# Complex decays through a tree of products: magnitude and rotation taken apart

## The chip, the cores and the metric

The kernel runs on one core of one Trainium2 chip. The core has TensorE (PE, with its weight loads as PEld), VectorE (DVE), ScalarE (ACT), GpSimd (POOL), and SyncE (SP), which here issues the DMAs. Time is device time in microseconds. The kernel before took 2026.26 us (median of 3 runs, 2023.4 to 2030.06).

## The reference

An attention with a decaying complex state feeds a mixture of four experts and a feed-forward layer. Cut to what matters (B, H, S, D = 4, 8, 768, 48):

```python
mag = np.sqrt(a_re * a_re + a_im * a_im)
scale = np.minimum(mag, 0.999) / (mag + 1e-06)
a_re_n, a_im_n = (a_re * scale, a_im * scale)
for t in range(S):
    ar, ai = (a_re_n[:, :, t, :, None], a_im_n[:, :, t, :, None])
    new_re = ar * S_re - ai * S_im
    new_im = ar * S_im + ai * S_re
    kv = np.einsum('bhd,bhe->bhde', k[:, :, t], v[:, :, t])
    S_re, S_im = (new_re + kv, new_im)
    y[:, :, t] = np.einsum('bhd,bhde->bhe', q[:, :, t], S_re)
```

Then, on x = y as 3072 rows of 384: for each expert e, `out += p[:, e] * (relu(x @ w1[e]) @ w2[e])` with p normalised over the experts (384 to 1024 to 384); and last `leaky(out @ w_in) @ w_out` (384 to 2048 to 384, slope 0.01). Every row of q, k and the decays has its own complex decay per step and per feature, so the weight of key s for query t is the product of the decays from s + 1 to t.

## The kernel before, in words

**Attention by chunks.** A chunk is 128 steps of one batch, all eight heads: 24 chunks, six for each batch. A feature pair of heads lies on partitions 0 to 47 and 64 to 111, four such pairs side by side, so one plane of a chunk is 128 partitions x 512 elements (`WIDTH`). Inside a chunk the products of decays are made by a binary tree: `T[0]` holds the normalised decays (planes real, minus imaginary, imaginary), and `join` makes `T[l+1]` from neighbours of `T[l]`, seven levels, four DVE operations each (two products, a sum, a negation). At level l a block has 2m = 2^(l+1) steps. The queries of its second half are multiplied by the decay of the first half, the keys of its first half by the decay of the second, so that both always refer to a block's edge: `products_q` and `sum_q` (levels 0 to 6), `products_k` and `sum_k` (levels 1 to 6) do that complex product in three DVE operations of 512 elements each (L658, L659, L690 and L680, L681, L699). Before each level ACT copies the queries that are about to change into `qx` (`expand`, L444) and the unchanged half of the keys (`copy_k`), PE multiplies keys by queries (`scores`, s0 to s7, into two banks of `sc`), and DVE or ACT writes the level's scores into the matrix `A` under a mask (`merge`). After the last level PE turns the keys around (`transpose_k`), multiplies `A` by the values and the queries by the state `st` (`output`, L949), and makes the chunk's share of the state (`share`); DVE decays the state by `T[7]` and adds the share (`state`).

**Normalisation.** For the next chunk: ACT squares and takes Sqrt (L426 to L432), POOL sums (`norm_products` a, b, c), DVE takes reciprocals in two halves (L591, L593) and corrects the root by one step. POOL also makes q*k for the diagonal (`diagonal`) and clears the odd imaginary keys (`prepare`).

**Experts and feed-forward.** Rows go in eight blocks of 384 (three chunks). For each of 48 hidden slices j (32 of the experts, 16 of the feed-forward) PE makes `hps` = weights x rows (`mlp_in`, L994, nine matmuls: each factor is split into a high and a low part), ACT writes the high part of `hid`, DVE the low part (`low`, L855 for the experts, L860 after), and PE multiplies into `ops` (`mlp_out`, L1008), three steps behind (`LAG`). `hps` has two banks: in the experts' half `mlp_in` of slice j waits for the low part of slice j - 2. DVE also weighs each expert's result into `acc` (`combine`, at j = 11, 19, 27 and 32) and copies the finished block out (`rows`, at j = 3 of the next phase). The weights are split once, in 48 pieces: ACT the high part, POOL the low (`split_low`, L399), SP stores them and from then on loads them again for each block.

**Order.** `phases` runs nine phases: one with attention alone (three chunks, 27 weight pieces, nine in each chunk), seven mixed ones in which block g goes through the experts while the three chunks of block g + 1 go through attention (the first with the other 21 pieces, at even j up to 40), and one with the last block alone. In a phase j counts 48 slots, 16 for each chunk. What each engine does for attention in slot j is written by hand: `PE_AT`, `ACT_AT`, `DVE_AT`, `POOL_AT` (a "+" means: for the next chunk). In a slot PE runs `mlp_in`, its attention work, then `mlp_out`; DVE runs the low part of slice j - 1, then `rows` or `combine`, then its attention work; ACT the high part of slice j, then its list, then a weight piece. Every engine works through its list in order and waits at semaphores.

Of the kernel before, what the change touches and what calls it, by code (L numbers as in the profile page):

```python
# [5 lines left out]
ALU = mybir.AluOpType  # L6
# [23 lines left out]
RG = 3  # L30
RW = 3
# [8 lines left out]
ACT_AT = {0: ["k1"], 1: ["n1"], 2: ["x3", "n2"], 4: ["k2", "x4"], 5: ["k3", "x5"], 6: ["x6"], 7: ["k4"],  # L40
          8: ["x7", "k5"], 10: ["m6", "k6"], 11: ["m7"], 12: ["t"], 13: ["+k0", "+x1"], 14: ["y", "+v"],
          15: ["s", "+x2"]}
DVE_AT = {0: ["p1", "q1", "m0"], 1: ["r1", "a1", "m1"], 2: ["p2", "r2"], 3: ["q2", "m2", "n1"],
# [3 lines left out]
POOL_AT = {2: ["a"], 4: ["b"], 5: ["+d"], 6: ["c"], 14: ["+z"]}  # L47
# [16 lines left out]
def program(nc: bass.Bass, heads_in, values, w1, w2, w_in, w_out, probs, split, out):  # L64
    with ExitStack() as ctx:
# [3 lines left out]
        def sem(name):  # L69
# [24 lines left out]
        T = [sb(f"T{l}", [P, 2, 3, WIDTH >> l]) for l in range(LV + 1)]  # L94
        pq1, pq2, pk1, pk2 = (sb(n, [P, 2, WIDTH // 2]) for n in ("pq1", "pq2", "pk1", "pk2"))
        pt1, pt2 = (sb(n, [P, 2, WIDTH // 2]) for n in ("pt1", "pt2"))
        qx = sb("qx", [P, 2, 2, NP, 2, C // 2])
        n_mag, n_err, n_sq, n_rec, n_num = (sb(n, [P, WIDTH]) for n in
                                            ("n_mag", "n_err", "n_sq", "n_rec", "n_num"))
# [5 lines left out]
        zero = sb("zero", [P, 1])  # L105
# [13 lines left out]
        zero_p = sem("zero_p")  # L119
# [12 lines left out]
        n_pool = sem("n_pool")  # L132
        n_vec = sem("n_vec")
        k_zero = sem("k_zero")
# [5 lines left out]
        q_prod = sem("q_prod")  # L140
        k_prod = sem("k_prod")
        t_step = sem("t_step")
# [210 lines left out]
        def _(pool):  # L353
# [725 lines left out]
```

## Time and profile before

| what | value |
|---|---|
| median of 3 runs | 2026.26 us |
| the profiled execution | 2034.75 us |
| its span | 2032.8 us |
| PE busy | 1764.3 us (87%) |
| DVE busy | 1645.5 us (81%) |
| ACT busy | 719.0 us (35%) |
| POOL busy | 470.5 us (23%) |
| mean granted TensorE clock | 0.948 of full speed |

The profiled execution is the one from which all rows below come; it was 0.42% above the median of the runs. Busy time is an average over stages that differ: the phases begin (first `mlp_in` on a new block) at 243.9 us (first mixed), 499.3 (second mixed) and 1871.2 (last), so a share of the whole span says little of any of them. A busy PE is not a PE at its peak.

### The profile page before, as it was taken

Reading aid. Unit: us, or ns where it says so; the run is one execution under the profiler, and the core shown is the slowest. Engines: PE = TensorE matmul, PEld = TensorE weight load, DVE = VectorE, ACT = ScalarE, POOL = GpSimd, SP = SyncE. Lnnn points to the kernel's source line nnn. Section 1 sums busy time; section 2 is a strip of 40 time slices with the busy share of each in tenths; the row PEclk is TensorE's granted clock in tenths of the full one; section 3 lists DMA queues with packets and bytes.
Section 4 is the critical chain, followed back from the end, with each engine's and each line's share of the span. In section 5 each row is a group of like instructions: output and inputs, shape, how many; then the busy total and the mean of one; then the engine's idle time right before and its main releaser. Section 6 shows DMA issues by size and latency. Waiting matters only on the chain.

```text
span 2032.8 us, 31308 instructions
## 1 busy us (share of the span) xinstructions
PE 1764.3 (87%) x11112; PEld 1740.0 (86%) x11112; DVE 1645.5 (81%) x2611; ACT 719.0 (35%) x1382; POOL 470.5 (23%) x327
## 2 busy tenths in 40 slices
PE   1445579889899999899899999899899999899999
PEld 1445579889899899899899899898899899899999
DVE  8999998988986987978987987978987987973221
ACT  2334334343332442343342442343332443333112
POOL 3463452432220211211221311212311211200000
PEclk9666799999999999999999999999999999999999
DMA  3565488876664664655664664555664565555866
GB/s 84 161 199 170 140 288 308 263 249 211 192 205 130 202 202 161 185 179 182 189 202 134 203 202 160 172 184 179 185 197 154 187 201 163 166 170 192 265 215 226
DMA packets 154648, 389.03 MB, mean 191 GB/s; under 512 B 17024, under 2 KB 47744, under 8 KB 152192
## 3 DMA queue, kind: packets, MB, share of 16 engines
q1 hardware_dynamic: 154496, 387.04, 60.8%
q8 instruction: 91, 1.49, 0.3%
q14 instruction: 61, 0.50, 0.1%
HBM read 344.51 MB, written 42.47 MB: 190 GB/s over the span
## 4 chain that ended last, share of the span: by engine, by line
PE 49%; DVE 35%; issue 12%; ACT 1%; DVEq 0%; DMA 0%; ACTq 0%; SPq 0%
PE hps L994 18%; PE ops L1008 17%; DVE pk L681 6%; PE sc L908 5%; PE yps L949 5%; DVE pq L659 5%; DVE pq L658 4%; DVE pk L680 3%; DVE A L713 3%; DVE K L699 2%; DVE Q L690 2%; DVE hid L855 2%; DVE n_rec L593 2%; PE sc L962 1%; PE sc L923 1%
## 5 line engine op out<-in xcount | busy, mean ns | idle before, releaser
L1008 PE MATMUL ops<-wb,hid 128*128 128x384 f32 x3456 | 678.5, 341 | 4.8 <-DVE acc L810 2.0
L1008 PEld LDWEIGHTS ops<-wb,hid 128*128 128x128 f32 x3456 | 597.4, 189 | 6.2 <-issue 4.6
L994 PE MATMUL hps<-xt,wa 128*128 128x384 f32 x2304 | 459.0, 344 | 79.3 <-DVE hid L855 79.3
L994 PEld LDWEIGHTS hps<-xt,wa 128*128 128x128 f32 x2304 | 414.0, 193 | 88.8 <-issue 88.8
L908 PE MATMUL sc<-qx,K 128*128 128x128 f32 x2304 | 327.7, 303 | 117.6 <-DVE K L699 103.7
L908 PEld LDWEIGHTS sc<-qx,K 128*128 128x128 f32 x2304 | 320.4, 218 | 126.9 <-issue 126.9
L538 ACT ACTIVATE hid<-hps 128x384 fp32r<-128x384 f32 x256 | 125.7, 491 | 678.4 <-PE hps L994 676.8
L444 ACT ACTIVATE qx<-Q 64x512 f32<-64x512 f32 (+1 forms) x336 | 203.6, 606 | 307.6 <-DVE Q L690 265.7
L994 PE MATMUL hps<-x2t,wa 128*128 128x384 f32 x1152 | 217.5, 335 | 5.6 <-issue 5.4
L855 DVE SCALAR_TENSOR_TENSOR hid<-hps,hid 128x384 fp32r<-128x384 f32 x256 | 139.8, 546 | 84.1 <-ACT hid L538 84.0
L994 PEld LDWEIGHTS hps<-x2t,wa 128*128 128x128 f32 x1152 | 200.7, 188 | 7.2 <-issue 7.2
L681 DVE TENSOR_TENSOR pk<-K,T 128x512 f32<-128x512 f32 x140 | 161.0, 1150 | 0.0
L659 DVE TENSOR_TENSOR pq<-Q,T 128x512 f32<-128x512 f32 x164 | 158.8, 968 | 0.0
L658 DVE TENSOR_TENSOR pq<-Q,T 128x512 f32<-128x512 f32 x164 | 150.2, 916 | 0.5
L699 DVE TENSOR_TENSOR K<-pk 128x512 f32<-128x512 f32 x140 | 145.0, 1036 | 2.6
L690 DVE TENSOR_TENSOR Q<-pq 128x512 f32<-128x512 f32 x164 | 135.9, 829 | 13.0 <-ACT qx L444 9.2
L213 POOL TENSOR_TENSOR n_sq<-n_mag,n_err 128x512 f32<-128x512 f32 x23 | 33.2, 1442 | 477.1 <-ACT n_err L427 477.1
L541 ACT ACTIVATE hid<-hps 128x384 fp32r<-128x384 f32 x128 | 62.5, 489 | 208.5 <-issue 173.6
L399 POOL TENSOR_TENSOR w_split<-w_raw,w_split 128x768 fp32r<-128x768 f32 x48 | 99.4, 2077 | 142.2 <-ACT w_split L556 142.2
L680 DVE TENSOR_TENSOR pk<-K,T 128x512 f32<-128x512 f32 x140 | 122.0, 871 | 0.0
L860 DVE TENSOR_TENSOR hid<-act_t,hid 128x384 fp32r<-128x384 f32 x128 | 78.1, 610 | 53.9 <-ACT act_t L543 53.9
L771 DVE TENSOR_TENSOR xt<-yps,xt 128x384 fp32r<-128x384 f32 x24 | 13.4, 557 | 132.5 <-ACT xt L513 132.5
(95 smaller groups left out, 1893.6 us busy)
## 6 DMA issues: line engine op xcount, KB each, us to landing
wa<-split SPq DMA_DIRECT2D x384, 384.0 KB, 3.3
wb<-split SPq DMA_DIRECT2D x384, 384.0 KB, 4.0
split<-w_split SPq DMA_DIRECT2D x48, 768.0 KB, 4.5
ins<-heads_in SPq DMA_DIRECT2D x48, 384.0 KB, 7.8
w_raw<-w SPq DMA_DIRECT2D x64, 192.0 KB, 4.4
vd<-values SPq DMA_DIRECT2D x24, 192.0 KB, 3.8
out<-acc SPq DMA_DIRECT2D x8, 576.0 KB, 3.4
w_raw<-w_in SPq DMA_DIRECT2D x16, 192.0 KB, 5.7
```

What stands on the lines that cost most here:

```text
L444: act.activation(dst[r, 0:planes, :, hf, :].rearrange("p s a (t m) -> p (s a) t m", m=m), src[r].rearrange("p s (a t) m -> p (s a) t m", a ...
L538: act.activation(hid[:, j % RH, 0], hps[:, j % 2, 0:TB], ACT.Relu).then_inc(h_act, 1)
L658: dve.tensor_tensor(tmp[0], q, re(0), ALU.mult).then_inc(q_prod, 1)
L659: dve.tensor_tensor(tmp[1], q[:, ::-1], im(0), ALU.mult).then_inc(q_prod, 1)
L680: dve.tensor_tensor(tmp[2], k, re(1), ALU.mult).then_inc(k_prod, 1)
L681: dve.tensor_tensor(tmp[3], k[:, ::-1], im(1), ALU.mult).then_inc(k_prod, 1)
L690: dve.tensor_tensor(half(Q[:, c % 2], m, 1), tmp[0], tmp[1], ALU.add).then_inc(q_rdy, 1)
L699: dve.tensor_tensor(half(K[:, l % 2], m, 0), tmp[2], tmp[3], ALU.subtract).then_inc(k_rdy, 1)
L855: dve.scalar_tensor_tensor(h[:, 1], hps[:, j % 2, 0:TB], 0.0, h[:, 0].bitcast(F32), ALU.max, ALU.subtract).then_inc(h_lo, 1)
L908: mm = pe.matmul(sc[:, s % 2, cols], ins[:, c % 2, 1, a] if s == 1 else K[:, s % 2, pl, cols], qx[:, s % 2, pl, a].rearrange("p h t -> p ( ...
L994: mm = pe.matmul(hps[:, j % 2, 0:TB], w[:, a, k], x[:, c, k], start=(k + a + c == 0), stop=(k == KT_ - 1 and a == 1))
L1008: mm = pe.matmul(ops[:, t, 0:DM], hid[:, j % RH, a, t * C:(t + 1) * C], wb[:, j % RB, c], start=first and a + c == 0, stop=last and a == 1)
```

## The change

The normalised decay is written as a real modulus times a unit rotor. The moduli alone pass through the tree: `M[l+1]` is one real product of neighbours of `M[l]`, and a level of queries or keys is one product instead of three operations. The rotors' running product over the steps, `U`, is made on DVE in place: `up` multiplies the last rotor of each block's first half into that of its second, seven steps, `down` fills in the positions between, six steps, and `carry` first multiplies the last rotor of the chunk before into the first of this one, after POOL has brought it back to length one (`renormalise`). Queries and keys are turned once by `U` (`start_q`, `start_k`), both in the same sense, so that their real product carries the difference of the angles. The state is kept turned too, so `state` needs the real modulus `M[7]` alone.

The normalisation uses Abs_reciprocal_sqrt on ACT twice a chunk, with one correcting step on DVE, and no reciprocal on DVE; POOL's part of it goes. The product q*k for the diagonal moves from POOL to DVE (`diagonal`), the clearing of odd keys goes since all keys are complex from the start. The order lists change as shown; PE's does not.

```diff
-DVE_AT = {0: ["p1", "q1", "m0"], 1: ["r1", "a1", "m1"], 2: ["p2", "r2"], 3: ["q2", "m2", "n1"],
-          4: ["a2", "p3", "q3", "n2"], 5: ["m3", "r3", "a3", "p4", "q4"], 6: ["n3", "m4", "n4", "r4"],
-          7: ["a4", "p5", "q5", "m5"], 8: ["r5", "a5", "p6", "q6"], 9: ["r6", "+t0"], 10: ["a6", "+t1"],
-          11: ["+t2", "+t3"], 12: ["+t4", "+t5", "+t6", "+q"], 13: ["+p0", "+r0"], 14: ["y", "+q0"], 15: ["s"]}
-POOL_AT = {2: ["a"], 4: ["b"], 5: ["+d"], 6: ["c"], 14: ["+z"]}
+ACT_AT = {0: ["k1", "+n1"], 2: ["x3", "+n2"], 4: ["k2", "x4", "+n3"], 5: ["k3", "x5"], 6: ["x6", "+k0"], 7: ["k4"],
+          8: ["x7", "k5"], 10: ["m6", "k6"], 11: ["m7"], 12: ["t"], 13: ["+x1"], 14: ["y", "+v"],
+          15: ["s", "+x2"]}
+DVE_AT = {0: ["k1", "q1", "m0", "+n1"], 1: ["m1"], 2: ["q2", "+d"], 3: ["m2", "+n2"], 4: ["k2", "q3"],
+          5: ["m3", "k3", "q4", "+n3"], 6: ["m4", "+c", "+u0", "+u1"], 7: ["k4", "q5", "m5"],
+          8: ["k5", "q6", "+u2", "+u3", "+u4"], 9: ["+u5", "+u6", "+e5", "+e4", "+e3"], 10: ["k6", "+e2", "+e1"],
+          11: ["+e0", "+j"], 13: ["+q0"], 14: ["y", "+k0"], 15: ["s"]}
+RENORM_AT = 10
...
+            def renormalise(n, c):
...
+                pool.tensor_tensor(r_sq[:], last, last, ALU.mult).then_inc(unit, 1)
...
+                pool.tensor_tensor(r_one[:], r_sq[:, 0], r_sq[:, 1], ALU.add).then_inc(unit, 1)
...
+                pool.tensor_scalar(r_one[:], r_one[:], -0.5, 1.5, ALU.mult, ALU.add).then_inc(unit, 1)
...
+                pool.tensor_tensor(r_last[:], last, r_one[:].unsqueeze(1).broadcast_to([P, 2, NP]), ALU.mult)\
+                    .then_inc(unit, 1)
...
             def norm(b, c, step):
...
+                elif step == 2:
+                    act.wait_ge(n_vec, n * 9 + 2)
+                    act.activation(n_re[:], n_sp[:], ACT.Abs_reciprocal_sqrt).then_inc(n_act, 1)
+                    act.wait_ge(n_act, i + 3)
+                    act.activation(n_im[:], n_re[:], ACT.Square).then_inc(n_act, 1)
...
+                    act.activation(n_re[:], n_mag[:], ACT.Abs_reciprocal_sqrt, bias=eps[:, 0:1], scale=-1.0)\
+                        .then_inc(n_act, 1)
+                    act.wait_ge(n_act, i + 5)
+                    act.activation(n_im[:], n_re[:], ACT.Square, scale=1e-3).then_inc(n_act, 1)
+                    act.wait_ge(n_act, i + 6)
+                    act.activation(n_re[:], n_im[:], ACT.Identity, bias=neg1[:, 0:1]).then_inc(n_act, 1)
...
+                if step == 1:
+                    dve.wait_ge(n_act, n * 7 + 2)
+                    dve.tensor_tensor(n_s[:], n_re[:], n_im[:], ALU.add).then_inc(n_vec, 1)
+                    dve.wait_ge(n_vec, i + 1)
+                    dve.scalar_tensor_tensor(n_sp[:], n_s[:], TINY, n_s[:], ALU.is_lt, ALU.add).then_inc(n_vec, 1)
+                    dve.scalar_tensor_tensor(n_ar[:], n_s[:], TINY, ar, ALU.is_lt, ALU.add).then_inc(n_vec, 1)
                 elif step == 2:
...
+                    dve.tensor_tensor(n_sp[:], n_sp[:], n_im[:], ALU.mult).then_inc(n_vec, 1)
+                    dve.wait_ge(n_vec, i + 4)
+                    dve.scalar_tensor_tensor(n_g[:], n_sp[:], -3.0, n_re[:], ALU.add, ALU.mult).then_inc(n_vec, 1)
+                    dve.wait_ge(n_vec, i + 5)
+                    dve.scalar_tensor_tensor(U[:, par, 0], n_ar[:], -0.5, n_g[:], ALU.mult, ALU.mult).then_inc(n_vec, 1)
+                    dve.scalar_tensor_tensor(U[:, par, 1], ai, -0.5, n_g[:], ALU.mult, ALU.mult).then_inc(n_vec, 1)
+                    dve.scalar_tensor_tensor(n_mag[:], n_s[:], 0.5, n_g[:], ALU.mult, ALU.mult).then_inc(n_vec, 1)
+                else:
...
+                    dve.scalar_tensor_tensor(M[0][:, par], n_mag[:], -0.999, n_re[:], ALU.max, ALU.mult)\
                         .then_inc(n_vec, 1)
...
+                    join(n, c, 0)
...
+                    dve.tensor_tensor(qa[:], odd, pairs(M[0][:, par])[:, :, 1], ALU.mult).then_inc(q1_rdy, 1)
+                    dve.wait_ge(q1_rdy, n * 2 + 1)
+                    dve.tensor_tensor(q1[:], qa[:], pairs(U[:, par, 0])[:, :, 1], ALU.mult).then_inc(q1_rdy, 1)
...
+            def join(n, c, l):
...
+                dve.tensor_tensor(M[l + 1][:, c % 2], both[:, :, 0], both[:, :, 1], ALU.mult).then_inc(m_step, 1)
...
+            def turn(x, y, at, shape):
...
+                if len(shape) == 3:
...
+                    dve.tensor_tensor(out, x.unsqueeze(2).broadcast_to([P, 2, 2, size]),
+                                      y.unsqueeze(1).broadcast_to([P, 2, 2, size]), ALU.mult).then_inc(rot, 1)
...
+                    dve.tensor_tensor(out[:, 0], x[:, 0:1].broadcast_to(shape), y, ALU.mult).then_inc(rot, 1)
+                    dve.tensor_tensor(out[:, 1], x[:, 1:2].broadcast_to(shape), y, ALU.mult).then_inc(rot, 1)
...
+                dve.wait_ge(rot, at)
+                dve.tensor_tensor(y[:, 0], out[:, 0, 0], out[:, 1, 1], ALU.subtract).then_inc(rot, 1)
+                dve.tensor_tensor(y[:, 1], out[:, 0, 1], out[:, 1, 0], ALU.add).then_inc(rot, 1)
...
+            def up(n, c, l):
...
+                both = U[:, c % 2].rearrange("p s (j w) -> p s j w", w=2 * m)
+                turn(both[:, :, :, m - 1], both[:, :, :, 2 * m - 1], n * ROTS + UP_AT + 3 * l, [WIDTH // (2 * m)])
...
+            def down(n, c, l):
...
+                turn(both[:, :, :, 0:J - 1, 2 * m - 1], both[:, :, :, 1:J, m - 1],
+                     n * ROTS + DOWN_AT + 4 * (LV - 2 - l), [NP, J - 1])
...
             def start_q(n, b, c):
...
+                dve.tensor_tensor(Q[:, c % 2], U[:, c % 2], qm[:].unsqueeze(1).broadcast_to([P, 2, WIDTH]),
                                   ALU.mult).then_inc(q_rdy, 1)
...
+            def level_q(n, b, c, l):
...
+                dve.tensor_tensor(q, q, decay(c, l, 0), ALU.mult).then_inc(q_rdy, 1)
...
+            def level_k(n, b, c, l):
...
+                dve.tensor_tensor(half(K[:, l % 2], 1 << l, 0), half(K[:, (l - 1) % 2], 1 << l, 0), decay(c, l, 1),
+                                  ALU.mult).then_inc(k_rdy, 1)
```

## Rows read from the trace of the kernel before

**Rows 1.** The page: the chain that ended last, by engine

```profile
PE 49%; DVE 35%; issue 12%; ACT 1%; DVEq 0%; DMA 0%; ACTq 0%; SPq 0%
```

**Rows 2.** Stages: busy us of PE, PEld, DVE, ACT, POOL; then PEclk, DMA

```profile
0.00:243.90 243.90, 102.57 (x516) 97.60 (x517) 230.65 (x308) 83.38 (x136) 110.32 (x84) 0.73 0.52 152
243.90:499.50 255.60, 220.63 (x1367) 215.49 (x1366) 226.89 (x331) 101.39 (x191) 95.71 (x56) 0.95 0.77 259
499.50:1871.20 1371.70, 1284.70 (x8335) 1271.72 (x8334) 1149.87 (x1905) 503.07 (x990) 264.44 (x187) 0.98 0.58 180
1871.20:2032.80 161.60, 156.39 (x901) 155.22 (x900) 38.07 (x70) 31.12 (x67) 0.00 (x0) 1.00 0.73 236
```

**Rows 3.** Waits of PE, one mixed phase: line, waited for, us, times, longest

```profile
PE hps L994 <- DVE hid L855: 10.2, 4, 3.6
```

**Rows 4.** PE in order of time: prologue, then the last mixed phase

```profile
162.76 1.87 PE L949 MATMUL yps<-Q,spad 128*128 128x128 f32 x8
235.23 1.91 PE L949 MATMUL yps<-Q,spad 128*128 128x128 f32 x8
...
1787.52 1.05 PE L949 MATMUL yps<-Q,spad 128*128 128x128 f32 x8
1858.47 1.05 PE L949 MATMUL yps<-Q,spad 128*128 128x128 f32 x8
```

**Rows 5.** DVE in order of time in a mixed phase, POOL idle: start, us

```profile
932.07 0.68 DVE L658 TENSOR_TENSOR pq<-Q,T 128x512 f32<-128x512 f32 x1
932.67 0.68 DVE L659 TENSOR_TENSOR pq<-Q,T 128x512 f32<-128x512 f32 x1
933.39 0.69 DVE L690 TENSOR_TENSOR Q<-pq 128x512 f32<-128x512 f32 x1
...
937.33 0.42 DVE L615 TENSOR_TENSOR pt<-T 128x256 f32<-128x256 f32 x1
937.66 0.42 DVE L616 TENSOR_TENSOR pt<-T 128x256 f32<-128x256 f32 x1
938.12 0.42 DVE L618 TENSOR_TENSOR T<-pt 128x256 f32<-128x256 f32 x1
...
943.26 0.17 DVE L615 TENSOR_TENSOR pt<-T 128x8 f32<-128x8 f32 x1
943.35 0.16 DVE L616 TENSOR_TENSOR pt<-T 128x8 f32<-128x8 f32 x1
943.54 0.17 DVE L618 TENSOR_TENSOR T<-pt 128x8 f32<-128x8 f32 x1
```

**Rows 6.** The same for POOL and DVE in the same microseconds

```profile
923.29 1.47 POOL L229 TENSOR_TENSOR T<-ins,n_num 128x512 f32<-128x512 f32 x1
...
923.55 1.75 DVE L699 TENSOR_TENSOR K<-pk 128x512 f32<-128x512 f32 x1
925.22 1.75 DVE L658 TENSOR_TENSOR pq<-Q,T 128x512 f32<-128x512 f32 x1
```

**Rows 7.** DVE by line and shape: count, busy us, mean ns, idle

```profile
L681 DVE TENSOR_TENSOR pk<-K,T 128x512 f32<-128x512 f32 x140 | 161.0, 1150 | 0.0
...
L628 DVE TENSOR_TENSOR Q<-T,ins 128x1024 f32<-128x1024 f32 x24 | 29.4, 1225 | 0.4
...
L596 DVE SCALAR_TENSOR_TENSOR n_num<-n_err,n_mag 128x512 f32<-128x512 f32 x24 | 16.4, 682 | 0.0
```

**Rows 8.** ACT by line and shape, columns as in rows 7

```profile
L430 ACT ACTIVATE n_mag<-n_sq 128x512 f32<-128x512 f32 x24 | 15.2, 632 | 4.2 <-POOL n_sq L213 2.5 <-DVE n_sq L213 1.2
...
L430 ACT ACT_TABLE_LOAD x1 | 1.3, 1283 | 0.0
```

**Rows 9.** POOL by line and shape, columns as in rows 7

```profile
L399 POOL TENSOR_TENSOR w_split<-w_raw,w_split 128x768 fp32r<-128x768 f32 x48 | 99.4, 2077 | 142.2 <-ACT w_split L556 142.2
```

**Rows 10.** DVE in order of time at the start: start, us

```profile
12.04 1.54 DVE L213 TENSOR_TENSOR n_sq<-n_mag,n_err 128x512 f32<-128x512 f32 x1
...
37.92 0.69 DVE L658 TENSOR_TENSOR pq<-Q,T 128x512 f32<-128x512 f32 x1
```

More of the change, by code:

```diff
@@ L104, in program @@
         p_nrm = sb("p_nrm", [P, CT, E])
-        zero = sb("zero", [P, 1])
+        eps = sb("eps", [P, 1])
+        neg1 = sb("neg1", [P, 1])
         p_sum = sb("p_sum", [P, CT])
@@ new lines, in pairs, with diagonal @@
+            def pairs(ap):
+                return ap.rearrange("p (j two) -> p j two", two=2)
+            def join(n, c, l):
+                if l:
+                    dve.wait_ge(m_step, n * LV + l)
+                both = pairs(M[l][:, c % 2])
+                dve.tensor_tensor(M[l + 1][:, c % 2], both[:, :, 0], both[:, :, 1], ALU.mult).then_inc(m_step, 1)
+            def diagonal(n, b, c):
+                dve.wait_ge(in_ld[c % 2], landed(b, c))
+                dve.wait_ge(sc_done, floor((n - 1) * 8 + 1))
+                q, k = (ins[:, c % 2, i].rearrange("p a b -> p (a b)") for i in (0, 1))
+                dve.tensor_tensor(qk[:], q, k, ALU.mult).then_inc(qk_prod, 1)
@@ L683, in sum_q @@
-            def sum_q(n, b, c, l):
-                m, J, Tl, tmp, re, im = level(c, l)
-                dve.wait_ge(q_prod, n * 14 + 2 * l + 2)
+                return pairs(M[l][:, c % 2])[:, :, which].unsqueeze(1).unsqueeze(3).broadcast_to([P, 2, J, m])
+            def level_q(n, b, c, l):
+                q = half(Q[:, c % 2], 1 << l, 1)
+                dve.wait_ge(q_rdy, n * 7 + l)
+                dve.wait_ge(m_step, n * LV + l)
                 dve.wait_ge(qx_rdy, n * 14 + 2 * l + 2)
@@ L756, in attend @@
                 n = n_of(b, c)
-                if what == "q":
+                kind, at = what[0], int(what[1:] or 0)
+                if what == "q0":
                     start_q(n, b, c)
-                elif what[0] == "p":
-                    products_q(n, b, c, int(what[1]))
-                elif what[0] == "q":
-                    sum_q(n, b, c, int(what[1]))
-                elif what[0] == "r":
-                    products_k(n, b, c, int(what[1]))
-                elif what[0] == "a":
-                    sum_k(n, b, c, int(what[1]))
+                elif what == "k0":
+                    start_k(n, b, c)
+                elif kind == "q":
+                    level_q(n, b, c, at)
+                elif kind == "k":
+                    level_k(n, b, c, at)
+                elif kind == "n":
+                    norm(b, c, at)
+                elif kind == "d":
+                    diagonal(n, b, c)
+                elif kind == "c":
+                    carry(n, c)
+                elif kind == "u":
+                    up(n, c, at)
+                elif kind == "e":
+                    down(n, c, at)
+                elif kind == "j":
+                    for l in range(1, LV):
+                        join(n, c, l)
                 elif what == "y":
```

337 lines of the change are left out of this document (131 added, 206 removed).

## The prediction

> **What bounds the kernel now.** I read the chain of waits first, then busy time by stage, then the waits of PE inside a stage, then PE and DVE in order of time. The chain gives PE 49% and DVE 35% of the span [rows 1], so there are two limits, and the table by stage (busy time of each engine, granted clock, share of DMA) tells where each holds [rows 2]. In the prologue (attention only, three chunks) DVE is busy 230.7 of 243.9 us and PE 102.6, at a granted clock of 0.73: DVE is the limit. In the last phase (experts and feed-forward only, 161.6 us) the granted clock is 1.00 and PE is the limit. In between run seven mixed phases of three chunks: the first takes 255.6 us, the other six 1371.7, or 228.6 each. There PE is near its limit but not at it: in one of them it stands 10.2 us waiting for DVE's low halves of `hid` [rows 3].
>
> The floor of a mixed phase is read from the one chunk in which PE hardly waits: from the start of one output product to the next 70.95 us [rows 4]. Taking out what only that chunk lacks (one transpose group) and has (the phase's own transposes and their wait) I estimate 70.1 us a chunk and 1.6 a phase: 211.9 us. So 228.6 - 211.9 = 16.7 us a phase is all that DVE can give back there; it holds the waits and the slower clock behind each (granted 0.98 in the stage).
>
> DVE's time has two parts. Alone, a two-input operation on 512 elements starts 0.60 us after the one before, or 0.72 if it needs that one's result; on 256 elements 0.33 or 0.46; on 16 or fewer some 0.1 or 0.19 [rows 5]. While POOL runs a two-input operation, DVE's take 1.75 and follow at 1.67 us [rows 6]: each microsecond of POOL costs DVE about 0.6. POOL is busy 110.3 us in the prologue and 264.4 in the six mixed phases, 14.7 a chunk [rows 2].
>
> **The change on DVE, per chunk** (starting distances of rows 5; an estimate where a size lies between).
> - Levels. Before: 39 operations of 512 elements (seven levels of queries and six of keys, three each; six groups, the dearest [rows 7] at a mean of 1150 ns, POOL's share included), alone 39 x 0.64 = 25. After: 12 x 0.60 = 7.2.
> - Starting values. Before 1.8 (one of 1024 elements, mean 1225 ns [rows 7], one of 512). After: two of 1024 and three of 256, 3.6.
> - Tree. Before 28 operations, four a level, 7.6. After: six real products 1.4, and the seventh counted with the normalisation.
> - Rotors, new: 3 to carry the last chunk's rotor, 21 up, 24 down. The largest up step is 1024 elements and two of 256 (1.25 + 0.33 + 0.46); with the smaller ones up 6.3, down 6.2, carry 0.5: 13.0.
> - Normalisation. Before 5.4, of which two reciprocals. After: nine of 512, four of them on the result before (4 x 0.72 + 5 x 0.60 = 5.9; a scalar_tensor_tensor costs as much, 682 ns [rows 7]), and three of 256, 1.1: 7.0.
> - Diagonal product, from POOL: 0.6. Merges 4.3 and the output's low half 0.5 stay; the state update falls from 3.0 to 1.6.
>
> Sum before 47.6, after 39.2. As a check, the prologue's chunk before: 47.6 + 0.6 x some 33 us of POOL (110.3 less the constants made at the start, by three) = 67.4, and a few waits, against 72.5 measured [rows 4].
>
> **POOL.** The normalisation, the diagonal product and the clearing of K go; four operations on at most eight elements come. Left beside DVE are only the 48 weight pieces, 2.08 us each [rows 9], 27 in the prologue and 21 in the first mixed phase. In the other six phases DVE wins 0.6 x 14.7 = 8.8 a chunk on top.
>
> **ACT.** Seven small operations instead of four, some 1.7 us a chunk more; ACT is busy 503 of 1371.7 us [rows 2], so PE's time hides it. If that cover went, 24 x 1.7 = 41 us.
>
> Abs_reciprocal_sqrt takes the place of Sqrt. Before, the table for Sqrt was loaded once, 1283 ns, and 24 chunks of Sqrt between Relu and Prelu asked for no other [rows 8]. I take the same for the new function: no load in the loop. The Trainium skill, ScalarE: Activation LUTs, section Table sets: the hidden batching unit, says that each set has one expensive function and that going to another set costs a load each way, which speaks against a new function among others. By that rule the sum would be that of the third rival; the trace agrees with it as far as one load per set, and cannot show which set holds the new one.
>
> **The sum, stage by stage.**
> 1. Prologue. The serial start gets longer: from 12.04 us the first chunk's work was done at 37.92 [rows 10]; new chain 1.9 + 1.5 (ACT) + 3.2 + 2.1 (ACT) + 1.9 + 0.6 + 12.5 + 1.4 + 2.1 + 1.6 = 28.8, so 40.8, 2.9 later. Then a chunk: 39.2 + 9 pieces x 2.08 x 0.6 = 50.4, and some 6 us in which DVE stands (it waits for ACT's expansion after a chunk's start, in slot 5, and for the output product at the end, where its own work used to cover it): 56, against 72.5. First chunk with 6 or 7 pieces and PE free some 3 us before DVE: 40.8 + 53 + 56 + 53 = 203; I take 204, 40 less.
> 2. First mixed phase. DVE needs 39.2 + 11 for the experts + 21 pieces / 3 x 2.08 x 0.6 = 59 a chunk, under PE's 70, so PE sets it: 211.9 + 8 for pieces that fall on full slots = 220. The phase's DMA, 259 GB/s at a share of 0.77 [rows 2], comes to 301 GB/s and 0.89 over 220 us: it can hold PE's pace, just, and is no term of its own.
> 3. Six mixed phases. DVE 50 of 70 a chunk. Its order matters more than its sum, since in the first 32 steps PE's product j+2 waits for the low half of j. Slots that exceed PE's 3.1 or 4.9: slot 3 (acc copies 1.5, a merge, normalisation 3.2), 5 (3.7), 6 (4.4), 8 (3.3), each with 0.5 for `hid`. Followed slot by slot, DVE enters slot 6 some 3.3 us late and its low half is still some 1 us early for PE. So 213 each, 1 us left: 1278, 94 less.
> 4. Last phase unchanged: 161.6.
>
> 204 + 220 + 1278 + 162 = 1864, and 2 us outside the span: 1866 against 2034.75 of that execution. The median shown is 0.42% below it; so 1858.
>
> **Unknown costs.** The rotors lie up to 128 elements apart in memory, and no row has such steps. Nearest is the tree's product of 256, which reads every second element at 0.33 [rows 5]: no loss, and that I take. The far end is the rate beside POOL, 2.8 times [rows 6]. Below nothing I see no reason to go: the same elements move. Twice the price for rotors alone adds 13 a chunk: the mixed phases still hide most of it (63 of 70), the prologue grows by 39, full slots by some 30. That is the upper end. Lower end: the prologue without stalls (190), every phase at 211.9: 1840 + 2, in the median's terms 1833; I give it 8 us more.
>
> **Rivals.**
> - PE's waits stay. They come from the place of `hid`'s low half in DVE's order, not from DVE's sum. For: DVE is busy 1149.9 of 1371.7, so it has idle time already, and yet PE waits. Against: in exactly the microseconds before such a wait DVE's operations run at POOL's 1.75, which goes. Then 204 + 236 + 1372 + 162 + 2 = 1976, in the median's terms 1968. Chance 0.12.
> - Slower: rotors, pairs and the levels' broadcasts run at the far rate. It decides from 26 us more of DVE a chunk (76.2, the present pace, less 50). At 33 more a chunk takes 83 us: 300 + 275 + 1494 + 162 + 2 = 2233, some 2224. Against it: stepped and broadcast operands in rows 5 cost nothing. Chance 0.04.
> - Table loads: two Abs_reciprocal_sqrt a chunk with Relu in between, four loads of 1.28 us [rows 8], 24 x 5.1 = 123 us of ACT in front of the Relu that PE waits for; half of it hidden gives 1920. Chance 0.05.
>
> **How the numbers follow.** The forecast has 0.79 and gives the time, 1858. Range 1825 to 1935: it takes in the table loads and the doubled rotors, and leaves out the waits that stay (0.12), the slower case (0.04) and a little below. A change within 0.3% (6 us, what a measurement can tell) has 0.01; slower 0.04; faster 0.95.
>
> **What would show it.** Right: the first product of the mixed phases near 204 us; later phases 212 to 214 us apart, PE's wait for `hid` almost gone and clock 1.00; DVE's level operations at 0.68 us throughout outside the weight pieces; POOL near zero after the first mixed phase. Wrong: an up or down step well over its size's time in rows 5 (rotors dear), ACT_TABLE_LOAD in the loop, or PE waiting for `hid` in slots 6 to 9 as long as before.

## The result, and the profile after

The changed kernel takes 1869.92 us (median of 4 runs, 1868.99 to 1870.87); the kernel before, in the runs beside it, 2028.16 (4 runs, 2023.4 to 2031.16). The ratio is 0.9222 [0.9201, 0.9242]: faster by 158 us. The profiled execution took 1869.36 us, with a span of 1867.3.

The stages of after, in the columns of [rows 2] (start and end, length, busy time of PE, PEld, DVE, ACT and POOL, granted clock, share of DMA, GB/s):

```profile
0.00:206.20 206.20, 92.60 (x516) 88.68 (x516) 179.94 (x356) 90.10 (x148) 64.11 (x66) 0.78 0.61 180
206.20:439.00 232.80, 214.60 (x1365) 210.90 (x1364) 176.80 (x348) 106.13 (x199) 48.52 (x31) 0.96 0.84 284
439.00:1705.50 1266.50, 1257.13 (x8336) 1250.53 (x8336) 892.90 (x2018) 533.99 (x1042) 12.26 (x56) 1.00 0.63 195
1705.50:1867.30 161.80, 156.43 (x901) 155.23 (x900) 38.10 (x70) 31.13 (x67) 0.00 (x0) 1.00 0.73 236
```

Against [rows 2]: the prologue is 37.7 us shorter, the first mixed phase 22.8, the six later ones 105.2 together, and the last is as before. In the six, DVE falls from 63.9 to 49.6 us a chunk (1149.9 and 892.9 over 18) and POOL from 14.7 to 0.7; PE is busy in 1257 of 1266 us, and its clock is 1.00. So there PE is left as the limit; the kernel e4 below, with the same matmuls, shows 1.7 us a phase still to gain. The chain of waits says it too (share of the span by engine; before [rows 1]):

```profile
PE 77%; DVE 12%; issue 3%; ACT 3%; DMA 1%; DVEq 0%; SPq 0%; ACTq 0%
```

PE's three longest waits in one later phase, 650 to 862 us (line, what it waited for, us in total, times, longest). The `hid` wait of [rows 3] is gone:

```profile
PE hps L1005 <- issue: 0.6, 1, 0.6
PE ops L1019 <- DMA wb<-split: 0.6, 1, 0.6
PE hps L1005 <- ACT act_t L530: 0.5, 1, 0.5
```

In the first mixed phase it is still there, at the head of the list:

```profile
PE hps L1005 <- DVE hid L875: 7.8, 6, 3.3
PE sc L902 <- DVE st L760: 2.8, 1, 2.8
PE ops L1019 <- DVE acc L830: 2.6, 1, 2.6
PE ops L1019 <- DVE acc L826: 2.6, 1, 2.6
```

DVE of after in order of time (start, us) shows why. First in the prologue, where the first level's product starts at 43.56 us, against 37.92 in [rows 10]; then in the first mixed phase, where a product in the normalisation, 0.68 us when POOL is idle, takes 2.29 beside a weight piece on POOL (its line is shown with it); then in a later phase, where rotors and levels run alone:

```profile
43.56 0.69 DVE L708 TENSOR_TENSOR Q<-Q,M 128x512 f32<-128x512 f32 x1
...
216.83 2.30 POOL L377 TENSOR_TENSOR w_split<-w_raw,w_split 128x768 fp32r<-128x768 f32 x1 [0.88 <-ACT w_split L543]
217.39 2.29 DVE L582 SCALAR_TENSOR_TENSOR n_ar<-n_s,ins 128x512 f32<-128x512 f32 x1
...
1103.88 1.11 DVE L630 TENSOR_TENSOR pr<-U 128x512 f32<-128x512 f32 x1
...
1106.53 0.68 DVE L708 TENSOR_TENSOR Q<-Q,M 128x512 f32<-128x512 f32 x1
```

### The profile page after: what moved, and what is told of

It reads as the page before. It is cut to its first block, busy times and chain, and to the rows that moved or that the text cites. A ratio compares the mean times of both kernels' runs of the same rounds, so it can differ in the third digit from the quotient of the medians.

```text
span 1867.3 us, 30982 instructions
## 1 busy us (share of the span) xinstructions
PE 1720.8 (92%) x11112; PEld 1705.3 (91%) x11112; DVE 1287.7 (69%) x2790; ACT 761.4 (41%) x1454; POOL 124.9 (7%) x153
## 4 chain that ended last, share of the span: by engine, by line
PE 77%; DVE 12%; issue 3%; ACT 3%; DMA 1%; DVEq 0%; SPq 0%; ACTq 0%
PE hps L1005 29%; PE ops L1019 28%; PE sc L919 11%; PE yps L960 6%; DVE U L640 2%; PE sc L973 2%; DVE pr L630 2%; ACT qx L434 1%; DVE U L641 1%; DVE pr L636 1%; PE sc L934 1%; DVE hid L875 1%; DMA wb<-split 1%; DVE pr L637 1%; PE sc L902 1%
## 5 line engine op out<-in xcount | busy, mean ns | idle before, releaser
L1005 PE MATMUL hps<-xt,wa 128*128 128x384 f32 x2304 | 445.3, 337 | 7.8 <-DVE hid L875 7.8
L919 PE MATMUL sc<-qx,K 128*128 128x128 f32 x2304 | 300.2, 287 | 66.8 <-DVE K L719 46.6
L919 PEld LDWEIGHTS sc<-qx,K 128*128 128x128 f32 x2304 | 294.7, 203 | 70.1 <-issue 51.0
L434 ACT ACTIVATE qx<-Q 64x512 f32<-64x512 f32 x288 | 182.3, 633 | 57.0 <-PE sc L919 22.4
L708 DVE TENSOR_TENSOR Q<-Q,M 128x512 f32<-128x512 f32 x140 | 99.8, 713 | 148.2 <-ACT qx L434 148.2
L734 DVE COPY_PREDICATED A<-masks,sc 128x512 f32<-128x512 int32 x120 | 114.3, 953 | 4.5 <-PE sc L919 4.2
L377 POOL TENSOR_TENSOR w_split<-w_raw,w_split 128x768 fp32r<-128x768 f32 x48 | 97.9, 2043 | 271.4 <-ACT w_split L543 263.4
L640 DVE TENSOR_TENSOR U<-pr 128x4 f32<-128x4 f32 (+11 forms) x332 | 102.0, 307 | 11.4
L630 DVE TENSOR_TENSOR pr<-U 128x1024 f32<-128x1024 f32 (+6 forms) x168 | 98.0, 584 | 10.4 <-DVEq L706 4.8
L719 DVE TENSOR_TENSOR K<-K,M 128x512 f32<-128x512 f32 x140 | 95.4, 682 | 0.1
L641 DVE TENSOR_TENSOR U<-pr 128x4 f32<-128x4 f32 (+11 forms) x332 | 92.8, 280 | 0.0
L454 ACT ACTIVATE K<-K 128x512 f32<-128x512 f32 x140 | 89.1, 637 | 1.8 <-DVE K L691 0.2
```

The costliest lines, as they stand in the source:

```text
L434: act.activation(dst[r, 0:planes, :, hf, :].rearrange("p s a (t m) -> p (s a) t m", m=m), src[r].rearrange("p s (a t) m -> p (s a) t m", a ...
L630: dve.tensor_tensor(out, x.unsqueeze(2).broadcast_to([P, 2, 2, size]), y.unsqueeze(1).broadcast_to([P, 2, 2, size]), ALU.mult).then_inc(ro ...
L640: dve.tensor_tensor(y[:, 0], out[:, 0, 0], out[:, 1, 1], ALU.subtract).then_inc(rot, 1)
L641: dve.tensor_tensor(y[:, 1], out[:, 0, 1], out[:, 1, 0], ALU.add).then_inc(rot, 1)
L708: dve.tensor_tensor(q, q, decay(c, l, 0), ALU.mult).then_inc(q_rdy, 1)
L734: dve.copy_predicated(A[:].rearrange("p h (j two m) -> p h j two m", two=2, m=m)[:, :, :, 1, :], masks[:, s - 1].rearrange("p (j m) -> p j ...
```

## The experiments

My theory: two things together make the gain. POOL's work leaves, so that DVE's two-input operations run at 0.68 us and not 1.75; and the levels at one operation instead of three make the room on DVE for what POOL did. The rival: the shorter list of operations is the gain by itself, and POOL would have been in nobody's way. On record before e1 to e3 ran stood a narrower theory too: a mixed phase loses nothing as long as DVE's sum stays under PE's 70 us a chunk. All lengths of phases below are from one first `mlp_in` on a new block to the next; "later" is the mean over the six later mixed phases. Each row is one execution; those of the kernel before lie between 2023.4 and 2035.0, so a few us in the last column tell nothing.

| kernel | prologue | first mixed | later | DVE busy a chunk, later | run |
|---|---|---|---|---|---|
| before | 243.9 | 255.6 | 228.6 | 63.9 | 2034.75 |
| after | 206.2 | 232.8 | 211.1 | 49.6 | 1869.36 |
| e1: POOL's products again | 227.6 | 246.0 | 217.6 | 55.0 | 1942.52 |
| e2: levels of three | 254.7 | 271.4 | 237.2 | 65.2 | 2113.93 |
| e3: both | 275.8 | 290.5 | 257.9 | 71.8 | 2278.36 |
| e4: before, POOL narrow | 216.3 | 230.1 | 209.4 | 55.7 | 1866.74 |
| e8: before, POOL's work on DVE | 230.5 | 248.3 | 224.6 | 61.7 | 1989.81 |
| e5: weight pieces narrow | 183.4 | 215.8 | 210.9 | 49.6 | 1827.89 |
| e6: weight pieces on DVE | 210.4 | 221.8 | 211.1 | 49.6 | 1861.94 |
| e7: rotors side by side | 200.6 | 226.7 | 210.1 | 48.0 | 1851.22 |
| e10: levels of three, last third | 222.7 | 243.0 | 215.6 | 54.7 | 1922.62 |

### e1, e2, e3: each half of the change taken back in time alone

e1 gives POOL ten products of 512 elements a chunk in the slots where the old normalisation had its own; they read a constant and write to scratch.

```diff
+PAD_AT = {2: (1, 1), 4: (3, 8), 5: (1, 8), 6: (5, 9)}
...
+                pool.wait_ge(n_vec, n * 9 + after)
...
+                for _ in range(times):
...
+                    pool.tensor_tensor(pad_out[:].rearrange("p (a t) -> p a t", t=C), same, same, ALU.mult).then_inc(pad, 1)
```

e2 puts two more operations of that size on DVE in front of each level's product; e3 does both.

```diff
+                for _ in range(2):
+                    dve.tensor_tensor(lev_out[:].rearrange("p (a t) -> p a t", t=C), same, same, ALU.mult).then_inc(lev, 1)
```

> The changed kernel, with ten two-input operations of 512 elements per chunk put back on POOL (into a scratch tile), where POOL had them before. At some 1.6 us each they cost DVE 0.6 x 16 = 9.6 us a chunk. Theory (PE is the limit of a mixed phase as long as DVE's sum stays under PE's 70 us a chunk; 50 + 9.6 = 60): prologue 206 + 27 = 233 us, first mixed phase 233 to 243, later phases 211 to 214 each, in all 1900 to 1925. Rival (PE's waits before came from POOL's operations falling on the slots whose low half of hid PE waits for, whatever DVE's sum): later phases 220 or more each, in all 1960 or more.

> The changed kernel, with two more DVE operations of 512 elements (into a scratch tile) ahead of each of the 12 level products of a chunk, as many as before the change; POOL stays free. 24 x 0.72 = 17 us a chunk more on DVE, 67 of PE's 70. Theory (the sum decides): prologue 206 + 45 = 251, first mixed phase some 250, later phases 212 to 217, in all 1940 to 1970. Rival (order decides: three operations for k and q in one slot make the low half late): later phases 224 or more, in all 2010 or more.

> Both of the two before at once: POOL's ten operations and the levels of three. DVE needs 50 + 9.6 + 17 = 77 us a chunk, over PE's 70. Theory (the sum decides, and either part of the change alone would have been enough in a mixed phase): the gain is gone, later phases 228 to 238, in all 2030 to 2090. Rival (the two costs add up stage by stage): the sum of the two losses measured alone.

Measured, against after's median: 73 us more for POOL alone, 244 for the levels alone, 408 for both, which is 92 more than their sum. The theory of the sum failed in all three. It had e1's later phases at 211 to 214 us, and they took 217.6 (its rival had 220 or more); it had e2's at 212 to 217, and they took 237.2, as the rival by order said; and e3 lies above its 2030 to 2090 and above the sum of the two losses.

e1's stand-ins are lighter than what they stand for: they add 5.4 us of DVE a chunk (55.0 less 49.6), where e4 below puts the cost of POOL's old products at 8.2. So the 73 us are rather too little. The six later phases of e1, and PE's longest wait in one of them, 720 to 950 us:

```profile
473.60:1778.90 1305.30, 1264.88 (x8336) 1249.64 (x8335) 990.64 (x2019) 533.77 (x1042) 226.37 (x226) 1.00 0.61 190
```

```profile
PE hps L1023 <- DVE hid L893: 6.7, 6, 1.6
```

The wait for `hid` is back, with DVE's list unchanged. In order of time on PE it falls in the microseconds in and behind POOL's burst of five products:

```profile
717.86 5.93 POOL L384 TENSOR_TENSOR pad_out<-ident 128x512 f32<-128x512 f32 x5 [1.46 <-DVE M L612]
...
721.21 1.80 PE L1023 MATMUL hps<-xt,wa 128*128 128x384 f32 x9 [0.67 <-DVE hid L893]
...
727.96 1.80 PE L1023 MATMUL hps<-xt,wa 128*128 128x384 f32 x9 [1.59 <-DVE hid L893]
```

The later phases of e2 and of e3:

```profile
526.10:1949.60 1423.50, 1305.37 (x8336) 1277.49 (x8336) 1173.62 (x2438) 536.25 (x1042) 12.26 (x56) 0.98 0.56 174
```

```profile
566.30:2113.60 1547.30, 1342.52 (x8335) 1308.37 (x8335) 1292.43 (x2438) 538.61 (x1042) 224.15 (x226) 0.95 0.52 160
```

e2 is slower than the kernel before, though POOL is out of the way: without the cheaper levels DVE has no room for rotors and normalisation. So neither half alone is the gain of this change.

### e4, e8: the old tree, with POOL's work gone or moved

e4 is the kernel before with all POOL products of the normalisation and the diagonal on 8 of 512 columns from the second chunk on. e8 is the kernel before with these products done by DVE, in slots 2, 5 and 7, where POOL had them in 2, 4, 5 and 6; nothing is left out.

```diff
 # e4
+            w = slice(0, 8 if n else WIDTH)
...
-                eng.tensor_tensor(n_sq[:], n_mag[:], n_err[:], ALU.add).then_inc(n_pool, 1)
+                eng.tensor_tensor(n_sq[:, w], n_mag[:, w], n_err[:, w], ALU.add).then_inc(n_pool, 1)
...
 # e8
-POOL_AT = {2: ["a"], 4: ["b"], 5: ["+d"], 6: ["c"], 14: ["+z"]}
+POOL_AT = {14: ["+z"]}
+DVE_AT = {..., 2: ["A", ...], 5: [..., "B"], 7: [..., "C", "D"], ...}
```

> The kernel before, with POOL's part of the normalisation and of the diagonal cut from 512 to 8 columns (the rest of these products is left out); everything on DVE, ACT and PE stays. DVE needs 47.6 + 11 = 59 us a chunk in a mixed phase without POOL beside it. Theory (the sum decides): later phases 212 to 215 as in the changed kernel though all levels have three operations; prologue 244 - 26 = 218, first mixed phase 238, in all 1890 to 1910. Rival (the waits come from the place of the low half of hid in the order before): later phases 222 or more, in all 1950 or more.

> The kernel before, tree and levels as they were, with POOL's nine products of the normalisation and the diagonal product done by DVE in slots 2, 5 and 7; POOL keeps the clearing of K and the weight pieces. It asks whether moving that work off POOL is enough by itself. DVE then is busy some 62 us a chunk in a mixed phase (55.7 with POOL's part left out, and ten times 0.65). Theory (a mixed phase stretches once DVE's busy time passes some 57 of PE's 70 us, since the low half of hid has its place in DVE's order; 63.9 gave 228.7 before and 65.2 gave 237 with levels of three): later phases 218 to 228, prologue 230 to 240, in all 1945 to 2000. Rival (POOL beside DVE was the whole loss): later phases 209 to 213, in all 1885 to 1910.

e4, prologue and later phases:

```profile
0.00:216.30 216.30, 97.56 (x516) 92.80 (x516) 202.69 (x309) 83.08 (x136) 77.13 (x84) 0.76 0.58 172
...
446.50:1702.90 1256.40, 1252.49 (x8336) 1250.58 (x8335) 1002.35 (x1906) 501.54 (x991) 65.02 (x187) 1.00 0.63 197
```

The tree of complex products with three operations a level is as fast as the change, 1866.74 against 1869.92, once POOL is quiet: in the later phases PE is at its limit with DVE at 55.7 us a chunk, 8.2 less than the 63.9 of before. It is faster than the theory on record had it (212 to 215 a phase, 1890 to 1910 in all). e1 has nearly the same busy time on DVE, 55.0, and its phases are 8 us longer. So a sum of DVE's time alone does not tell a phase's length. That it is the place in the list which tells it, this pair does not show, since the two lists differ in more; e10 tests it. And e4 does less work. e8 does all of it, POOL's share on DVE; its later phases:

```profile
478.80:1826.60 1347.80, 1280.76 (x8336) 1270.18 (x8336) 1110.07 (x2076) 501.76 (x991) 5.69 (x17) 0.98 0.60 184
```

That is 1989.81, against 2030.61 for the kernel before beside it: 41 us of some 160, within what its theory had. This answers what the new arithmetic is for. Moving POOL's products is worth a quarter of the gain; the rest needs the levels' 27 operations fewer a chunk, which leave room for them, as e2 shows from the other side.

### e10: the same extra work where PE's deadline is looser

e2's extra operations only in the last chunk of each phase, which runs beside the feed-forward. There `mlp_in` of slice j + 2 waits for ACT's part of slice j and not for DVE's low half; the low half is needed three slots on, by `mlp_out`.

```diff
+                if c % CT == CT - 1:
+                    twice()
```

> The changed kernel, with the levels of three (17 us more on DVE) in the last of the three chunks of a phase alone, beside slots 32 to 47, where PE's product j+2 does not wait for the low half of j. With them in all chunks a phase grew by 26 us, 11 in each of the first two chunks and 4 in the last. Theory (the deadline of the low half, not the sum): later phases 212 to 217, prologue 206 + 17 = 223, in all 1900 to 1925. Rival (what DVE lacks in one chunk is paid in the next, so the sum of a phase counts): a third of 26, later phases 219 or more, in all 1940 or more.

```profile
465.70:1759.20 1293.50, 1266.70 (x8337) 1257.60 (x8336) 985.16 (x2156) 532.95 (x1042) 12.24 (x56) 0.99 0.62 191
```

A later phase is 4.5 us longer than in after; in e2, with the work in all three chunks, 26.1. A third of the work costs a sixth. In e2 itself the three thirds of a phase (from `mlp_in` of slice 0, 16 and 32) grew by 11.0, 10.9 and 4.2 us. Room on DVE does not explain that: in after it stands idle 17.5, 24.6 and 20.2 us in these thirds, and the extra work takes 15 to 16 in each. PE's longest wait between 720 and 950 us, in e2 and then in e10:

```profile
PE hps L1018 <- DVE hid L888: 11.1, 9, 1.9
```

```profile
PE sc L934 <- DVE K L734: 2.7, 1, 2.7
```

In e10 no wait for `hid` is left, only one for the keys of a level. So what binds e2 most is the first 32 steps, in which product j + 2 waits for the low half of j in DVE's list; its waits for `acc` and for the keys come behind.

The sum is not without weight either. In the first mixed phase e10 loses 10.2 us (243.0 against 232.8): beside the weight pieces DVE is busy 51.5 of the last third's 62.5 us already, and the extra work does not fit. And e1, with the same mean on DVE as e10 (55.0 and 54.7 us a chunk), loses 6.5 a phase against 4.5: the place moves the price, but this pair alone would not have shown it.

### e5, e6: the weight pieces

e5 narrows the pieces' low part on POOL to 4 of 384 columns; e6 does the whole of it on DVE, one slot after ACT's part.

```diff
 # e5
-                pool.tensor_tensor(w_split[:, j % 2, :, 1], w_raw[:, j % RW],
+                pool.tensor_tensor(w_split[:, j % 2, :, 1, 0:4], w_raw[:, j % RW, :, 0:4],
 # e6
+                    if j and piece_at(moe, j - 1) is not None:
+                        split_low(piece_at(moe, j - 1))     # dve.tensor_tensor
```

> The changed kernel, with POOL's low part of each weight piece cut from 384 to 4 columns of each half (the rest of the low parts is left out); ACT's part and all DMAs stay as they are. It asks what holds the first mixed phase at 232.8 us, 21 above the later ones. Theory (POOL's pieces beside DVE): first mixed phase 212 to 217, prologue 175 to 190, in all 1815 to 1835. Rival (the pieces' DMAs, at a share of 0.84, or ACT's part): first mixed phase 226 or more, prologue 198 or more, in all 1850 or more.

> The changed kernel, with the low part of the weight pieces on DVE, one slot after ACT's part, and none on POOL. A piece of 768 elements costs DVE some 0.8 us; on POOL it cost DVE 2.04 x 0.6 = 1.2. Theory (DVE's total decides in the prologue and near it): 0.4 x 27 = 11 us less in the prologue, 5 to 10 less in the first mixed phase, in all 1845 to 1855. Rival (DVE, in order, now waits for ACT's part and for its stores): prologue 206 or more, in all 1867 to 1890.

Prologue and first mixed phase of e5, then of e6:

```profile
0.00:183.40 183.40, 87.14 (x516) 83.40 (x516) 152.46 (x356) 89.42 (x148) 22.73 (x68) 0.84 0.66 202
183.40:399.20 215.80, 208.99 (x1366) 206.91 (x1365) 153.71 (x349) 105.62 (x199) 12.63 (x31) 0.98 0.89 307
```

```profile
0.00:210.40 210.40, 95.28 (x516) 90.50 (x517) 173.65 (x381) 89.67 (x148) 12.89 (x41) 0.77 0.61 176
210.40:432.20 221.80, 211.05 (x1365) 207.38 (x1365) 173.18 (x372) 105.58 (x199) 1.75 (x8) 0.98 0.88 298
```

The pieces beside DVE cost 17 us of the first mixed phase and 23 of the prologue. Not the DMA: in e5 its share is 0.89 and the phase is the shortest. In e6 a piece costs DVE its own time and no more, and 11 of the 17 come back; in the prologue DVE is 6.3 us less busy, and yet it is 4.2 us longer. DVE now stands waiting for ACT's copies of the queries, 19.6 us in all against 11.4 in after, and ACT waits for the store of the piece two before. ACT's wait in the prologue, in after and in e6:

```profile
ACT w_split L543 <- DMA split<-w_split: 17.0, 9, 4.0
```

```profile
ACT w_split L535 <- DMA split<-w_split: 51.0, 17, 6.3
```

So e6's time, 1861.94, lies between its theory (1845 to 1855) and its rival (1867 to 1890): the first mixed phase went the way of the one, the prologue the way of the other. e5's time and stages are as its theory had them.

### e7: the rotors on neighbouring elements

The same operations, of the same sizes, on elements side by side; the running product itself is left out.

```diff
-                turn(both[:, :, :, m - 1], both[:, :, :, 2 * m - 1], n * ROTS + UP_AT + 3 * l, [WIDTH // (2 * m)])
...
+                turn(near[:, :, 0:J], near[:, :, J:2 * J], n * ROTS + UP_AT + 3 * l, [J])
...
-                turn(both[:, :, :, 0:J - 1, 2 * m - 1], both[:, :, :, 1:J, m - 1],
+                turn(near[:, :, :, 0:J - 1], near[:, :, :, 64:63 + J],
...
```

> The changed kernel, with the rotors' up and down steps on neighbouring elements instead of elements 2 to 128 apart, as many elements and operations as before (the running product is left out). Theory (steps of four elements and more cost DVE more; the 512-element up step takes 1.07 us alone in the changed kernel, one on neighbours should take 0.68): L630 of 512 at 0.68, products of 248 at 0.42 instead of 0.60, some 2 us a chunk less, prologue 5 to 8 us shorter, mixed phases as they are, in all 1858 to 1864. Rival (the size of the operand with two broadcast planes costs it, not the step): the same durations and 1867.

DVE by line and shape over the mixed phases, 500 to 1700 us (count, busy us, mean ns, idle before); after, then e7:

```profile
L630 DVE TENSOR_TENSOR pr<-U 128x512 f32<-128x512 f32 x16 | 17.8, 1113 | 0.5
...
L636 DVE TENSOR_TENSOR pr<-U 128x248 f32<-128x248 f32 x16 | 9.7, 607 | 0.5
...
L640 DVE TENSOR_TENSOR U<-pr 128x256 f32<-128x256 f32 x16 | 6.8, 426 | 0.6
L640 DVE TENSOR_TENSOR U<-pr 128x128 f32<-128x128 f32 x16 | 6.2, 389 | 0.6
```

```profile
L630 DVE TENSOR_TENSOR pr<-U 128x512 f32<-128x512 f32 x16 | 11.1, 691 | 0.5
...
L636 DVE TENSOR_TENSOR pr<-U 128x248 f32<-128x248 f32 x16 | 6.7, 417 | 0.5
...
L640 DVE TENSOR_TENSOR U<-pr 128x256 f32<-128x256 f32 x16 | 6.8, 426 | 0.6
L640 DVE TENSOR_TENSOR U<-pr 128x128 f32<-128x128 f32 x16 | 4.7, 292 | 0.5
```

The first up step (every second element; writes of 256) costs the same either way, 426 ns. From the second on (every fourth element and wider) it costs more: 1113 against 691 ns. Together 1.6 us of DVE a chunk, and 18 us of the run: 5.6 in the prologue, 6.1 in the first mixed phase, 1 in each later one. The durations are as its theory had them; the run is shorter than its 1858 to 1864, which left the mixed phases as they were.

### b1, b3: versions that beat both

b1 moves only the first mixed phase's pieces to DVE, and for the next chunk the rotors' last two steps down and the joins behind them one slot later. b3 moves all pieces, with a third buffer for them, so that ACT's part does not wait for the store of the piece two before (`qa` then shares the space of `pr`).

```diff
-          8: ["k5", "q6", "+u2", "+u3", "+u4"], 9: ["+u5", "+u6", "+e5", "+e4", "+e3"], 10: ["k6", "+e2", "+e1"],
-          11: ["+e0", "+j"], 13: ["+q0"], 14: ["y", "+k0"], 15: ["s"]}
+          8: ["k5", "q6", "+u2", "+u3", "+u4"], 9: ["+u5", "+u6", "+e5", "+e4", "+e3"], 10: ["k6", "+e2"],
+          11: ["+e1"], 12: ["+e0", "+j"], 13: ["+q0"], 14: ["y", "+k0"], 15: ["s"]}
...
 # b3 alone
+WS = 3
...
-        w_split = sb("w_split", [P, 2, 2, 2, DM], F32R)
+        w_split = sb("w_split", [P, WS, 2, 2, DM], F32R)
```

> A candidate: the changed kernel with the 21 weight pieces of the first mixed phase on DVE (the 27 of the prologue stay on POOL), and the rotors' last steps one slot later (slot 10 without e1; e1 in 11; e0 and the joins in 12), so that the combination of an expert's result in slot 11 comes on time. Theory: prologue 206, first mixed phase 221, later phases 210, in all 1848 to 1858. Rival (the later rotors make the next chunk's start late): 1865 or more.

> A candidate: all weight pieces on DVE, three buffers for a piece instead of two, and the rotors' last steps one slot later. With two buffers DVE's pieces made the prologue 4 us longer though DVE was busy 6 us less. Theory (it waited for ACT, and ACT for the store of the piece two before): prologue 198 to 204, in all 1840 to 1852. Rival (ACT's place in its own order is what DVE waits for): prologue 208 or more, in all 1853 to 1862.

Measured, timed together with the kernel before (2030.61, median of 9): b1 1849.43 (4 runs, 1849.0 to 1852.09), ratio 0.9109 [0.9094, 0.9124]; b3 1842.52 (5 runs, 1841.35 to 1846.31), ratio 0.9071 [0.9056, 0.9085]. Both lie below the change's 0.9222 [0.9201, 0.9242]. First mixed phase of b1; prologue, first mixed and later phases of b3:

```profile
207.70:426.10 218.40, 209.63 (x1365) 206.72 (x1364) 173.00 (x369) 105.66 (x199) 6.11 (x10) 0.98 0.88 303
```

```profile
0.00:201.00 201.00, 92.88 (x516) 88.96 (x517) 173.69 (x381) 89.32 (x148) 12.93 (x41) 0.79 0.61 185
201.00:421.20 220.20, 210.59 (x1365) 207.17 (x1364) 172.95 (x371) 105.68 (x199) 1.75 (x8) 0.97 0.88 301
421.20:1682.70 1261.50, 1254.64 (x8335) 1250.72 (x8335) 890.62 (x2018) 533.36 (x1042) 12.27 (x56) 1.00 0.63 196
```

With those operations shifted, a later phase is 0.9 us shorter than in after in b1, 0.8 in b3. b3's prologue is 9.4 us shorter than e6's at the same busy time of DVE. Its trace says why: with the third buffer ACT's wait for the store is gone from the prologue, and what ACT waits for before a piece is the load of the piece itself.

```profile
ACT w_split L536 <- DMA w_raw<-w: 29.1, 12, 6.3
```

DVE's wait for the queries falls with it, from e6's 19.6 us to 9.7. The shift of the rotors is in b3 too; b1, with the shift and POOL's pieces, has 207.7, so the shift alone is not the gain, though the two were not taken apart. Both times lie in what their theories had (1848 to 1858 and 1840 to 1852).

## Why the prediction held, and where its terms were off

The forecast's direction, size and cause held. Its stages: 1866 us in the profiled execution's terms, 1869.36 measured. That closeness is luck in part: the mixed phases have two errors of opposite sign, 12.8 us and -11.5.

- **Prologue**, 204 predicted, 206.2 measured. The first level started at 43.56 us, not 40.8. A chunk, from one output product to the next, took 57.3, not 56; before [rows 4] it was 72.5:

```profile
140.91 1.91 PE L960 MATMUL yps<-Q,spad 128*128 128x128 f32 x8
...
198.25 1.91 PE L960 MATMUL yps<-Q,spad 128*128 128x128 f32 x8
```

- **First mixed phase**, 220 predicted, 232.8 measured: the worst term. "PE sets it", with 8 us for pieces on full slots, was too small; e5 puts the pieces' price there at 17. The step that failed compared DVE's 59 us a chunk with PE's 70 and took what fits for hidden. The 59 itself was right (176.80 / 3 = 58.9).
- **Six later phases**, 213 each predicted, 211.1 measured. The floor of 211.9 that I estimated from [rows 4] was itself too high: e4 shows 209.4. The 1 us left of PE's wait for `hid` was not there.
- **DVE's sum.** 50 a chunk predicted, 49.6 measured. Within it the rotors' strides were priced at nothing, and e7 shows 1.6: a size off, by less than the 13 of my far bound. So the other terms were some 2 us too high, and the sum came out by their cancelling. One sign that I had named for being wrong, an up step well over its size's time, did show (1.11 us against 0.68); it was too small to matter. POOL's price was near: e4 shows 8.2 us a chunk for the 8.8 predicted.
- **The range's upper end** rested on the sentence that at 63 of 70 us a chunk the mixed phases still hide most of it. That is wrong. e2's phases, at 65.2, are 237.2 long, and e1's, at 55.0, already 217.6. Had the rotors cost twice their price, the time could have been well above the 1935 allowed. e2 and e10 show the reason: a deadline inside the list, in the first 32 steps.
- **The range's lower end** has a slip: 190, seven phases of 211.9 and 162 make 1835, not 1840. And the upper end comes out as 1866 + 39 + 30 = 1935, without the 0.42% that the other figures have.
- **ACT**, 1.7 us a chunk more: (533.99 - 503.07) / 18 = 1.7, hidden as said.
- **Into the median's terms.** I took 0.42% off, because the profiled execution of before lay that far above its median. After's profiled execution lies 0.03% below its own. These 8 us are most of the 12 by which 1858 is below 1869.92: one execution's distance from its median is not the kernel's.

The rivals. "PE's waits stay" fell: none is left in a later phase. Its place was rightly named, though; e1 brings the same wait back without an operation more on DVE. "Slower", by strides at the far rate, fell by its size: 1.6 us a chunk against the 26 from which it would have decided. "Table loads" fell; ACT by line and shape over the whole run of after shows two, for 48 calls of Abs_reciprocal_sqrt among Relu, Prelu, Square and Copy:

```profile
L404 ACT ACT_TABLE_LOAD x1 | 1.3, 1283 | 9.8 <-DMA ins<-heads_in 9.8
...
L408 ACT ACT_TABLE_LOAD x1 | 1.3, 1283 | 0.0
```

So the rule of the Trainium skill, ScalarE: Activation LUTs, section Table sets: the hidden batching unit, did not bite. A load for each change of set is not contradicted: no change of set is seen after the second load.

What stays open: the 6.4 us by which e5's first mixed phase exceeds e4's floor of 209.4, and whether the order alone could give e4's pace with all work done.

## What to carry to other kernels

On an in-order engine, compare each stretch of its list with the next deadline in it, not its sum with the other engine's sum: here 16 us more of DVE cost 11 us in either of the first two thirds of a phase and 4 in the last. Price a helper engine by what it takes from its neighbour: POOL's products slowed DVE's products of two operands in SBUF and left those with one in PSUM as they were. Moving such work to the neighbour alone paid a quarter here; for the rest the neighbour's list had to be shortened too. When an in-place scan over a tensor is new, look at its steps in bytes.

## What the runs showed of the hardware

**Steps of four elements and more are dear for DVE.** Of 4-byte elements, every second one costs nothing (426 ns for 256 either way), every fourth or wider 1113 ns against 691 for 512, 607 against 417 for 248 (after against e7). The Trainium skill, SBUF — State Buffer, section Specifications (TRN2), says that SBUF is read in lines of 16 bytes and that two hits in a line are needed for full bandwidth. e7 agrees: a step of 8 bytes has two hits in a line, one of 16 has one. I had weighed the steps without it.

**POOL holds up only some of DVE's operations.** DVE of e1 in order of time, during the POOL burst from 717.86 to 723.79 us:

```profile
718.16 1.26 DVE L618 TENSOR_TENSOR qa<-ins,M 128x256 f32<-128x256 f32 x1
719.45 1.15 DVE L620 TENSOR_TENSOR q<-qa,U 128x256 f32<-128x256 f32 x1
720.52 0.54 DVE L893 SCALAR_TENSOR_TENSOR hid<-hps,hid 128x384 fp32r<-128x384 f32 x1
720.99 0.69 DVE L752 COPY_PREDICATED A<-masks,sc 128x512 f32<-128x512 int32 x1
721.59 0.17 DVE L648 TENSOR_TENSOR pr<-r_last,U 128x16 f32<-128x16 f32 x1
721.79 0.90 DVE L658 TENSOR_TENSOR U<-pr 128x4 f32<-128x4 f32 x1
```

The products of 256 take 1.26 and 1.15 us instead of 0.42, and one of 4 elements 0.90 instead of 0.17. One of 16 elements, begun as a POOL product began, kept its 0.17. The low half and the merge, which read `hps` and `sc` in PSUM, keep their 0.54 and 0.69. The Trainium skill, GPSIMD Engine Reference, section 1. Specifications, says that the interfaces are shared and that DVE's instructions with two SBUF inputs contend; the rows agree. The rows also say why `hid` was late: not slowed itself, but queued behind products that were.
